# Attention, experts and an MLP on one core: where an expert tile's transposes stand among its matmuls

## The edit

TensorE interrupts the second half of the first layer after its tenth product, transposes the first half's rows and the tile before's output there, and then makes the last two products. The second half's rows are transposed after the first four products of the second layer. ScalarE takes the first half's rows ahead of `take_y`, and does the second half's rows and ReLU at the end of its list; VectorE takes the second half's low part last.

```diff
@@ ScalarE
-            def take_rows(g):
-                for half, done, turned, ready in ((0, hA_done, tA_done, rA_ready), (1, hB_done, tB_done, rB_ready)):
-                    act.wait_ge(done, g + 1)
-                    act.wait_ge(turned, g - 1)
-                    nc.scalar.activation(hrow[:, half * F // 2:(half + 1) * F // 2], psA[1][:, half, :], ACT.Copy).then_inc(ready, 1)
+            def take_rows(g, half):
+                done, turned, ready = ((hA_done, tA_done, rA_ready), (hB_done, tB_done, rB_ready))[half]
+                act.wait_ge(done, g + 1)
+                act.wait_ge(turned, g - 1)
+                nc.scalar.activation(hrow[:, half * F // 2:(half + 1) * F // 2], psA[1][:, half, :], ACT.Copy).then_inc(ready, 1)
...
                     g = first + i
+                    take_rows(g, 0)
                     take_y(g - 1)
-                    take_rows(g)
-                    take_h(g, psA[2], tA_done, tB_done, g)
+                    take_h(g, psA[2], tA_done, tB_done, g, (0,))
                     high_x2(g - 1, nc.scalar.snap(col, min_val=0, max_val=B * S))
                     ...
+                    take_rows(g, 1)
                     high_x(g + 1, nc.scalar.snap(nxt, min_val=0, max_val=B * S))
+                    take_h(g, psA[2], tA_done, tB_done, g, (1,))
@@ VectorE
-                    low_h(g, psA[2])
+                    low_h(g, psA[2], (0,))
                     low_x2(g - 1, nc.vector.snap(col, min_val=0, max_val=B * S))
                     ...
                     low_x(g + 1, nc.vector.snap(nxt, min_val=0, max_val=B * S))
+                    low_h(g, psA[2], (1,))
@@ TensorE
+            def w1_products(e, half, part, cs=range(DC)):
+                fs = slice(half * F // 2, (half + 1) * F // 2)
+                x, w = ((xth, w1h), (xtl, w1h), (xth, w1l[e % RING]))[part]
+                if part == 0:
                     pe.wait_ge(w1h_ready, 2 * e + half + 1)
+                elif part == 2:
+                    pe.wait_ge(w1_split, 2 * e + half + 1)
+                for c in cs:
+                    last = T.matmul(psA[1][:, half, :], x[:, c, :], w[:, c, fs], start=(part == 0 and c == 0),
+                                    stop=(part == 2 and c == DC - 1))
+                if part == 2 and DC - 1 in cs:
+                    last.then_inc((hA_done, hB_done)[half], 1)
...
-            def w2_products(e, g):
+            def w2_products(e, g, turning=False):
...
                         T.matmul(ps7[:, :], hTh[:, f, :], w2h[:, f, :], start=(f == 0), stop=False)
                         T.matmul(ps7[:, :], hTh[:, f, :], w2l[e % RING][:, f, :], start=False, stop=False)
+                        if turning and f == 1:
+                            turn_h(g, 1)
...
-                    w1_products(e, g)
+                    pe.wait_ge(xl_ready, g - 1)
+                    for part in range(3):
+                        w1_products(e, 0, part)
+                    for part in range(2):
+                        w1_products(e, 1, part)
+                    w1_products(e, 1, 2, range(0, 2))
                     turn_h(g, 0)
                     turn_y(g - 1)
-                    turn_h(g, 1)
-                    w2_products(e, g)
+                    w1_products(e, 1, 2, range(2, DC))
+                    w2_products(e, g, turning=True)
```

More of the change, by code:

```diff
@@ L1197, in take_xT, with low_h @@
                 V.tensor_copy(xT[:, :, n * P:(n + 1) * P], turn[n % 2].rearrange("p (c n) -> p c n", c=DC)).then_inc(xT_ready, 1)
-            def low_h(g, ps):
-                for half, high, ready in ((0, hAh_ready, hA_ready), (1, hBh_ready, hB_ready)):
+            def low_h(g, ps, halves=(0, 1)):
+                for half in halves:
+                    high, ready = ((hAh_ready, hA_ready), (hBh_ready, hB_ready))[half]
                     fs = slice(half * FC // 2, (half + 1) * FC // 2)
@@ L1546, in turn_x @@
                 last.then_inc(xT_done, 1)
-            def w1_products(e, g):
-                pe.wait_ge(xl_ready, g - 1)
-                for half, done in ((0, hA_done), (1, hB_done)):
+            def w1_products(e, half, part, cs=range(DC)):
+                fs = slice(half * F // 2, (half + 1) * F // 2)
+                x, w = ((xth, w1h), (xtl, w1h), (xth, w1l[e % RING]))[part]
+                if part == 0:
                     pe.wait_ge(w1h_ready, 2 * e + half + 1)
[L1553 to L1561, removed]
+                elif part == 2:
[5 more added lines that the diff above has]
+                    last.then_inc((hA_done, hB_done)[half], 1)
             def turn_h(g, half):
```

## The computation

```python
def _moe_ref(x, modality_id, w_gate, modality_bias, w1, w2):   # N, D, E, F = 1536, 512, 8, 1024
    ...
    for e in range(E):
        mask = e_idx == e
        if not mask.any():
            continue
        h = np.maximum(x[mask] @ w1[e], 0.0)
        out[mask] = gate_w[mask, None] * (h @ w2[e])
    return out.astype(np.float32)
```

## Baseline

| what | before |
|---|---|
| median of 3 runs | 741.42 us |
| profiled execution | 744.73 us, its span 742.9 us |
| TensorE matmul busy | 716.4 us (96%) |
| TensorE weight load busy | 607.1 us (82%) |
| VectorE busy | 571.4 us (77%) |
| ScalarE busy | 488.8 us (66%) |
| GpSimd busy | 330.2 us (44%) |

### Its profile

How to read it: one execution, slowest core, us unless ns; L and a number is a source line. 1 busy time by engine, 2 the same in 40 slices (tenths; PEclk the granted TensorE clock), 3 DMA queues, 4 the chain that set the end, 5 groups by cost and what they waited for, 6 DMA issues and landing times. The chain is left out here.

```text
span 742.9 us, 13117 instructions
## 1 busy us (share of the span) xinstructions
PE 716.4 (96%) x4017; PEld 607.1 (82%) x4017; DVE 571.4 (77%) x944; ACT 488.8 (66%) x902; POOL 330.2 (44%) x303
## 2 busy tenths in 40 slices
PE   5899999999999999999999999999999999999996
PEld 4789998989988778888888878778887888878884
DVE  6999999999999666449992181598788787887874
ACT  6877777877877654559993372565656656566562
POOL 7867777779741450000000000155554754556543
PEclk9999999999999999999999999999999999999998
DMA  3811111104142368328991000132322523225221
GB/s 120 298 48 40 58 37 47 52 24 163 40 145 103 110 184 329 118 112 317 346 367 47 0 29 0 30 113 85 112 86 85 170 86 112 86 86 169 85 84 57
DMA packets 40531, 85.05 MB, mean 114 GB/s; under 512 B 5584, under 2 KB 9840, under 8 KB 40496
## 3 DMA queue, kind: packets, MB, share of 16 engines
q1 hardware_dynamic: 37776, 77.01, 30.7%
q0 software_dynamic: 2000, 6.98, 2.9%
q10 hardware_dynamic: 720, 0.64, 0.2%
HBM read 76.82 MB, written 6.68 MB: 112 GB/s over the span
## 5 line engine op out<-in xcount | busy, mean ns | idle before, releaser
L603 POOL TENSOR_TENSOR hres<-hexp,hres 128x512 f32<-128x512 f32 x46 | 59.6, 1296 | 304.4 <-DVE hres L1272 304.3
L668 ACT ACTIVATE pTh<-psA 128x384 fp32r<-128x384 f32 x192 | 84.1, 490 | 47.1 <-PE psA L1380 47.1
L947 DVE TENSOR_TENSOR pTl<-psA,pTh 128x384 fp32r<-128x384 f32 x192 | 97.7, 550 | 5.9 <-ACT pTh L668 5.1
L1374 PE MATMUL psA<-K,Q 128*128 128x384 f32 x384 | 92.9, 366 | 4.4 <-ACT K L703 2.1
L940 DVE TENSOR_SCALAR_CACHE_REDUCE psA<-psA 128x768 f32<-128x768 f32 x96 | 91.8, 957 | 4.4 <-PE psA L1374 4.3
L659 ACT ACTIVATE probs<-psA,negmax 128x768 f32<-128x768 f32 x96 | 87.3, 910 | 2.5 <-DVE psA L940 2.5
L1220 DVE TENSOR_TENSOR wil<-rawi,wih 128x512 fp32r<-128x512 f32 x48 | 78.0, 1628 | 6.6 <-ACT wih L785 6.6
L857 ACT ACTIVATE habs<-psA 128x512 f32<-128x512 f32 x48 | 28.6, 597 | 76.8 <-PE psA L1636 76.8
L1204 DVE SCALAR_TENSOR_TENSOR hTl<-psA,hTh 128x512 fp32r<-128x512 f32 x32 | 21.4, 689 | 73.3 <-ACT hTh L765 72.9
L606 POOL TENSOR_TENSOR hsum<-hsum,hres 128x512 f32<-128x512 f32 x46 | 69.6, 1514 | 8.8 <-POOL hres L603 8.8
L1650 PE MATMUL psA<-woh,sh 128*128 128x512 f32 x184 | 72.1, 392 | 0.7 <-DVE sl L1289 0.7
(11 more groups left out here) (244 smaller groups left out, 1658.2 us busy)
## 6 DMA issues: line engine op xcount, KB each, us to landing
w2s<-in_moe_w SPq DMA_DIRECT2D x9, 2048.0 KB, 10.8
w1s<-in_moe_w SPq DMA_DIRECT2D x9, 2048.0 KB, 9.1
rawi<-in_moe_w_in SPq DMA_DIRECT2D x48, 256.0 KB, 2.7
rawo<-in_moe_w_out SPq DMA_DIRECT2D x48, 256.0 KB, 2.7
raw<-in_qk SPq DMA_DIRECT2D x16, 384.0 KB, 3.1
vs<-in_v SPq DMA_DIRECT2D x16, 192.0 KB, 2.4
x_rows<-X SPq DMA_DIRECT2D x1, 1728.0 KB, 6.4
x_rows<-X SPq DMA_DIRECT2D x1, 1512.0 KB, 5.5
```

Of the source, the lines that this page charges most:

```text
L668: nc.scalar.activation(pTh[u // TPGR % 2][:, g * TPH:(g + 1) * TPH, u % TPGR * P:(u % TPGR + 1) * P], psA[2][:, g, 0:HALF].rearrange("p (t ...
L947: V.tensor_tensor(pTl[u // TPGR % 2][:, g * TPH:(g + 1) * TPH, cols], psA[2][:, g, 0:HALF].rearrange("p (t n) -> p t n", t=TPH), pTh[u // ...
L1374: last = T.matmul(psA[u % 2][:, h, 0:HALF], qs[par][:, cols], ks[par][:, h * HALF:(h + 1) * HALF], start=start, stop=not start)
```

## Measured

About level: a run takes 0.45% less time than it did.

The changed kernel takes 740.0 us (median of 15 runs) beside 742.73 us for the kernel before (15 runs beside them): a ratio of 0.9955, 95% interval 0.9941 to 0.9968. It is 0.45% faster by that ratio, 3.3 us of 742.7; the two medians lie 2.7 us apart.

What follows compares the result with a forecast made beforehand. The prediction took TensorE, busy for 96% of the span, to bound the kernel. From 741.4 us it took 2.3 for the tiles and 0.2 for changes of expert, giving about 738.9 us, range 736.4 to 741.3.

Steps and rivals of the forecast that it cites:

- The size in a tile: Between the products of an expert tile on TensorE: 0.3 to 0.35 us of waiting covered, net gain 0.1 to 0.2 us.
- The switch: On TensorE in each tile: one more change from transposes to products, costing 0.07 us.
- the wait that remains: In each tile: none ahead of the second layer, a new stall of 0 to 0.15 us at the second half's rows.
- The change of expert: Where ScalarE also casts weights: wait reaches 1.0 us, one copy fewer precedes the ReLU, perhaps 1 us gained over all experts.
- the sum of 2.5 us: Whole kernel: 2.3 us gained over 15 tiles and 0.2 us at changes of expert, taken from 741.4 us.
- The rival: Second half's rows queue on ScalarE, 0.3 us late every tile; with switches 0.2 us a tile lost: 744.0 us; slower: chance 0.13.

## Afterwards

### Why the prediction was right

The forecast was 738.9 us, 0.34% faster than the 741.42 us of the kernel before. Measured was 0.45% faster: 740.0 beside 742.73 us, ratio 0.9955 (0.9941 to 0.9968). The kernel before itself took 1.3 us more in this comparison than where the forecast started.

**The cause.** TensorE spends less time waiting for ScalarE in every expert tile. Before, it had nothing but transposes between the two layers, while ScalarE copied the second half's rows (0.60 us) and took the first ReLU (0.60 us). The change puts products into both gaps. The traces show a tile's period fall from 12.36 to 12.13 us and the loop over the expert tiles from 186.1 to 182.9 us; the MLP behind it takes 272.4 us in both. Of the two moves on TensorE neither does it alone: with only the first half's transposes moved early the period was 13.03 us and the kernel took 755.1 us beside 743.1; with only the second half's transposes moved among the second layer's products it was 12.57 and 746.7 beside 743.1 us. Both of these kernels kept ScalarE's and VectorE's new lists. With only the first half's rows copied ahead of the output on ScalarE, the kernel took 742.15 us beside 742.1.

**The size in a tile: right in kind, a little small.** The prediction put the waits at 0.30 to 0.35 us and the net gain at 0.1 to 0.2; measured was 0.23. It took four transposes as 0.4 us. Four more in every tile cost 0.33 to 0.34, so twelve are about 1.01 us. With 48 products of 0.2268 us (10.89) and one switch of 0.06, the 12.36 us of before leave 0.40 us of waiting. After the change, 12.13 less 10.89, 1.01 and two switches leave 0.11. So 0.29 us of waiting went and 0.06 came back as a switch. The matmul rows of before say nearly the same:

```profile
401.63 0.50 PE L1380 MATMUL ps<-ident_r,yrow_bits 128*128 128x128 f32 x4
402.18 0.54 PE L1380 MATMUL psA<-ident_r,hrow_bits 128*128 128x128 f32 x4
402.67 0.50 PE L1579 MATMUL ps<-w2h,hTh 128*128 128x512 f32 x1
```

At 0.085 us each, four transposes from 401.63 are done at 401.97, and the second half's start 0.21 us later; those are done at 402.52, and the second layer starts 0.15 us later. That is 0.36 us.

**The switch: right.** One more change between transposes and products was put at 0.07 us, without a row to show it. With the output's transposes split off from the rows', an ordinary tile took 12.08 instead of 12.02 us: 0.06.

**Where the wait that remains stands: wrong.** The prediction let the second layer start without a wait and put 0 to 0.15 us ahead of the second half's transposes. It was the other way round. Its times for the first ReLU and for the products were close: counted from the first transpose's weight load at 397.59 us, the ReLU ended 1.33 us later (1.3 forecast) and the products streamed until about 1.40 (1.35 forecast). What it left out is the weight load of the next product, which waits for the ReLU as well: TensorE was ready for it at 398.72, and it started at 398.97 and took 0.19 us. So it was 0.25 us late, and about 0.11 us of that is lost: with the first transposes two products earlier, an ordinary tile took 12.02 us instead of 12.13. Ahead of the second half's transposes the weight load idles for 0.22 us while the product before still streams; on the kernel with the first transposes after the eighth product, moving the second ones behind six products instead of four changed the period by 0.02 us.

**The change of expert: wrong.** The prediction expected perhaps 1 us more from the first tiles of the experts, because the wait reaches 1.0 us there and one copy fewer precedes the ReLU; its sum counted 0.2 of it. That wait of 1.0 us stood in one tile only, the first of the last expert. The other six first tiles waited as long as ordinary ones do. These lines of before are ahead of the second half's transposes in the first tile of an early expert, and ahead of the first half's in the first tile of the last:

```profile
303.29 0.40 PEld L1380 LDWEIGHTS psA<-ident_r,hrow_bits 128*128 128x128 f32 x4 [0.20 <-ACT hrow L758]
439.19 0.39 PEld L1380 LDWEIGHTS psA<-ident_r,hrow_bits 128*128 128x128 f32 x4 [1.04 <-ACT hrow L758]
```

The six gained 0.23 us each, as ordinary tiles did. The tile with the longest wait stayed at 13.0 us, and its wait at 1.0: ahead of its first rows ScalarE has four casts of the expert's weights and two of the MLP's, and the change takes none of them away and wants the rows two products earlier. In the six others, with four casts of about 0.98 us, the rows were just in time for the tenth product. The changed kernel shows them ending at 336.80, 0.13 us before TensorE asks:

```profile
336.23 0.57 ACT L758 ACTIVATE hrow<-psA 128x512 f32<-128x512 f32 x1
336.93 0.54 PEld L1384 LDWEIGHTS psA<-ident_r,hrow_bits 128*128 128x128 f32 x4
```

Asked for after the eighth product, they came late and the tile took 12.43 us. With the rows copied ahead of the last cast, these tiles took 12.04 us and the whole kernel 737.39 us, ratio 0.9941 (0.9928 to 0.9953).

So the sum of 2.5 us came out near the 3.2 of the loop because the gain in each tile was larger than forecast (14 x 0.23 = 3.2 against 15 x 0.15 = 2.3), while the tile from which the 1.0 us was read gained 0.02.

**The rival** foresaw the second half's rows 0.3 us too late in every tile, at 744.0 us. The queue that it feared is there but short: ScalarE gets to these rows at 399.29, and they are final, as the last product's recorded end says, at 399.16. The weight load waits for them, but the product before it streams meanwhile, and next to nothing is lost.

### What to carry to other kernels

Before moving work into a gap, ask what that work covered where it stood: each of the two moves here lost time alone, because each left another wait bare. Take the loss from the matmuls' starts and not from idle time: what counts is by how much the next matmul starts later than the pace of the ones before. A weight load that idled for 0.22 us cost nothing where the next matmul started 0.22 us after the last, the pace being 0.227; one that idled for 0.66 us cost 0.44, though the matmul row showed only 0.23 us idle. And try the best place of an ordinary iteration against the iteration in which the helping engine has its rare, large task: the eighth product was best in one and worst in the other, until the helper's own list was reordered. A longest wait in a list belongs to one iteration; look which one before multiplying it.

### What the runs showed of the hardware

The weight load of a product runs while the product before still streams: loads of 0.19 us fit into a pace of 0.2268 us, and a weight load that idled for 0.20 us ahead of the second half's transposes cost at most 0.02 us of the period. The Trainium skill's page "TensorE: Matmul & The Clock Gate", section "Step-by-step: what each phase is for", says that the next weights load while the present matmul runs, and the trace agrees. An idle weight load is still not always free: ahead of the second layer 0.25 us of it cost about 0.11.

The first product behind a group of transposes is stretched: the second one starts about 0.30 us after it, where the pace is 0.227. One more such switch cost 0.06 us a tile.

A transpose of 128x128 cost 0.085 us where a row of eight was made one of twelve, though its records show 0.14 us for the weight load and 0.25 us for the matmul: such durations overlap and can't be added.

ScalarE's 128x512 copies and ReLUs from PSUM are recorded at 0.60 us and follow each other every 0.48 to 0.50 us. The Trainium skill's page "ScalarE: Activation LUTs", section "What ACT_TABLE_LOAD costs", gives 186 ns + 0.833 ns for each element of a row, by which 612 ns is the estimate here, and an overlap of about 93 ns between neighbours; the trace has 600, and an overlap of 100 to 120.
